# One block for the experts and the last stage: its loads behind a signal of GpSimd, and thirty identity matmuls ahead of the transposes

## The chip, the core and the metric

The kernel runs on one core of a Trainium2 chip. Its time is what the device takes for one execution, in microseconds; lower is better. The core has TensorE (matrix products), VectorE, ScalarE and GpSimd (elementwise work) and SyncE (here it only issues DMAs). The engines run side by side, each through its own list of instructions, and wait for one another on semaphores. TensorE's granted clock is given as a share of 2.4 GHz.

## The reference

Three stages follow one another on 1536 rows of 512 numbers, all in float32:

```python
attn_out = _attn_ref(q, k, v, n_sink, window)      # 2 x 8 heads, 768 positions, 64 wide
x = attn_out.transpose(0, 2, 1, 3).reshape(1536, 512)
...
out = x.copy()                                     # experts: rows with x @ w_skip > 0
for e in range(8):                                 # each such row goes to one of eight
    h = np.maximum(xc[mask] @ w1[e], 0.0)          # w1[e] 512 x 1024
    y[mask] = gate_w[mask, None] * (h @ w2[e])     # w2[e] 1024 x 512
out[do_compute] = xc + y
...
h = x @ w_in                                       # last stage: 512 x 2048
g = (a0 + a1*h + a2*h**2 + a3*h**3) / (1 + |b0|*|h| + |b1|*h**2 + 1e-6)
return g @ w_out                                   # 2048 x 512
```

Which rows go to which expert is known only once the kernel has computed it.

## The kernel before

**Three stages, three blocks.** `attention`, `mixture` (the experts) and `rational` (the last stage) each open a block of their own: in it every engine has one list of instructions, and at its end each engine drains its work and meets the other four before any goes on. Source line L558 is the opening of the experts' tiles and semaphores, and the trace books the end of that block there.

**The experts.** The rows of an expert are gathered in tiles of 128. A loop over four pairs of experts, with a branch for each tile, runs on TensorE, ScalarE and VectorE. For a tile TensorE transposes (L892), multiplies by w1 (L906), and multiplies high and low parts by w2 (L919: 24 products of 128 by 128 with 512 columns, into `route_xT_ps[1]`). VectorE scales the sum and adds the rows (L1093), and GpSimd scatters the tile to `mixed_dram` in DRAM by an indirect DMA (L824). After its last scatter GpSimd waits until all scatters have landed. During the loop ScalarE loads the pieces of w_in and of the first four row blocks of w_out, and ScalarE and VectorE split them in high and low parts (the last low part at L1107). SyncE loads the weights of the experts.

**The last stage.** Rows are worked on in 3 rounds of 512 (four tiles of 128). SyncE loads the first four tiles from `mixed_dram` (L1248; two go into `x2`, two into `den`), then the blocks of w_out (L1253). For each tile TensorE makes four transposes (L1330), ScalarE takes the high part (`x_hi`, L1404), and VectorE the low part (`x_lo`, L1485). When all four high parts of a round are there, TensorE begins `inner`: 12 products with 512 columns for each of 16 chunks of w_in (L1350). Each chunk then goes through ScalarE (L1417 to L1428), GpSimd (L1299, L1301), VectorE (reciprocal L1497, then L1499 and L1502) and ScalarE (`g_hi`, L1445), and `outer` multiplies it by w_out (L1363 to L1370). TensorE runs three chunks ahead with `inner`.

**Warming.** `keep_warm` (L512) is a run of n identity matmuls whose results nobody reads; each is listed as two passes. The last stage has ten of them ahead of the first transpose and two after each of the four:

```python
keep_warm(pe, keep, o_ps[0][:, 0:P], WARM_GATHER)   # 10
for i in range(MT):
    transpose(0, i, True)
    keep_warm(pe, keep, o_ps[0][:, 0:P], WARM_SPLIT) # 2
for c in range(LAG):
    inner(0, c)
```

Two small values are made at the start of the stage, each of one column: `den_bias` by a memset on GpSimd (L1309) and `b1_abs` on ScalarE (L1473). ScalarE's first `x_hi` is queued behind both.

Of the kernel before, what the change touches and what calls it, by code (L numbers as in the profile page):

```python
# [13 lines left out]
P = 128  # L14
# [4 lines left out]
W2_SPLITS = 4  # L19
# [530 lines left out]
def mixture(nc, z, keep, w1, w2, rows_dram, mixed_dram, w_in, w_out):  # L550
# [7 lines left out]
    with ExitStack() as ctx:  # L558
        sb = lambda name, shape, dt=F32: ctx.enter_context(nc.sbuf_tensor(name, shape, dt))
        ps = lambda name, shape, dt=F32: ctx.enter_context(nc.psum_tensor(name, shape, dt))  # L560
        sem = lambda name: ctx.enter_context(nc.semaphore(name))

# [107 lines left out]
        xs_copied = sem("xs_copied")  # L672
        y_stored = sem("y_stored")
        y_free = sem("y_free")
        w1_free = sem("w1_free")
        xT_done = sem("xT_done")
        xT_ready = sem("xT_ready")
# [60 lines left out]
                    last(e, par)  # L738
            return n

        block = ctx.enter_context(nc.Block())

        @block.sync
        def _(sp):
            for credited in (xT_ready, y_ready, y_done):
                sp.sem_inc(credited, 1)
            sp.sem_inc(hT_lo_ready, 2)
            sp.sem_inc(y_free, 2)
            for freed in (*raw_low, out_low):
                sp.sem_inc(freed, 1)  # L750

            load_w2_pieces(sp, z, keep, w2[0], None)
            for e in range(2):
                sp.dma_start(keep.w1_sb[e][:], w1[e].rearrange("(k p) f -> p k f", p=P)).then_inc(keep.w1_loaded[e], 16)
            load_w2_pieces(sp, z, keep, w2[1], 0)

            expert = lambda e: nc.s_assert_within(e, 0, z.E - 1, skip_runtime_bounds_check_because="loaded only where the expert is there")

            def load_w2(e):
                load_w2_pieces(sp, z, keep, w2[bass.ds(expert(e), 1)].rearrange("o f d -> (o f) d"), W2_SPLITS * (e - 1))  # L760

            def load_w1(e, pair, par):

                sp.wait_ge(w1_free, e - 1)
                sp.wait_ge(w1_loaded[par], (pair + 1) * 16)
                sp.dma_start(w1_sb[par][:], w1[bass.ds(expert(e), 1)].rearrange("o (k p) f -> p (o k) f", p=P)).then_inc(w1_loaded[par], 16)

            with sp.Fori(0, z.E // 2) as pair:
                with sp.If(pair > 0):
                    load_w2(pair * 2 + 1)  # L770
                with sp.If(pair < z.E // 2 - 1):
                    load_w1(pair * 2 + 2, pair, 0)
                    load_w2(pair * 2 + 2)
                    load_w1(pair * 2 + 3, pair, 1)

        @block.gpsimd
        def _(pool):
            pool.iota(iota_e[:], [[1, E]], base=0, channel_multiplier=0, allow_small_or_imprecise_dtypes=True).then_inc(iotas, 1)
            pool.iota(edges[:], [[P, TILES + 1]], base=0, channel_multiplier=0, allow_small_or_imprecise_dtypes=True).then_inc(iotas, 1)
            pool.iota(lane_id[:], [[1, P]], base=0, channel_multiplier=0, allow_small_or_imprecise_dtypes=True).then_inc(iotas, 1)  # L780
# [60 lines left out]
            stretch(0)  # L841
            with pool.If(n > 0):
                pool.wait_ge(y_stored, n * 16)

        @block.tensor
        def _(pe):
            def turn_rows(t):

                if t >= 2:
# [75 lines left out]

            tiles(pe, nothing, nothing, body, last, head=first)

        @block.scalar
        def _(act):
            for t in range(T):  # L930
                act.wait_ge(route_xT_done, t + 1)

                if t >= 2:
                    act.wait_ge(scored, t - 1)
                act.activation(route_xT[t % 2][:], route_xT_ps[t % 2][:], ACT.Copy).then_inc(route_xT_copied, 1)

                if t >= T - W2_SPLITS - 2 and t < T - 2:
                    split_w2_high(nc, z, keep, 0, (t - (T - W2_SPLITS - 2),))
            act.wait_ge(below_ready, 1)
            act.activation(weights[:], below[:], ACT.Exp).then_inc(exped, 1)  # L940

            act.wait_ge(keep.rows_stored, 32 * z.B)
            act.wait_ge(slots_done, 1)

            def first(n):
                with act.If(n > 0):
                    act.wait_ge(xT_done, 1)
                    act.activation(xT[:], xT_ps[:], ACT.Copy).then_inc(xT_ready, 1)  # L949

            def start(e, begin):

                act.wait_ge(y_done, 1 + begin)
                split_w2_high(nc, z, keep, e)

            def body(t, n, pair, par, between=nothing, early=nothing, late=nothing):

                act.wait_ge(y_done, 1 + t)
                for half in range(2):
                    act.wait_ge(h_done, t * 2 + half + 1)  # L960
                    f = slice(half * HALF, (half + 1) * HALF)
                    act.activation(hT_hi[:, f, :], h_ps[:, f, :], ACT.Relu).then_inc(hT_hi_ready, 1)
                    if half == 0:
                        early()
                with act.If(t + 1 < n):
                    act.wait_ge(xT_done, t + 2)
                    act.activation(xT[:], xT_ps[:], ACT.Copy).then_inc(xT_ready, 1)
                late()

            def load_raw(pair, par):  # L970

                act.wait_ge(raw_low[par], 1 + pair)
                act.dma_start(w_raw[par][:], w_in[bass.ds(pair * P, P), par * RAW:(par + 1) * RAW]).then_inc(raw_loaded[par], 16)
                if par == 1:
                    act.wait_ge(out_low, 1 + pair)
                    act.dma_start(out_raw[:], w_out[bass.ds(pair * P, P), :]).then_inc(out_loaded, 16)

            def split_high(pair, par):

                c = slice(par * RAW, (par + 1) * RAW)  # L980
                act.wait_ge(raw_loaded[par], (pair + 1) * 16)
                act.activation(keep.w_in_hi[:, bass.ds(pair, 1), c].rearrange("p o f -> p (o f)"), w_raw[par][:], ACT.Copy).then_inc(raw_high[par], 1)
                if par == 1:
                    act.wait_ge(out_loaded, (pair + 1) * 16)
                    act.activation(keep.w_out_early[:, bass.ds(pair, 1), 0].rearrange("p o d -> p (o d)"), out_raw[:], ACT.Copy).then_inc(out_high, 1)

            tiles(act, first, start, body, nothing, early=load_raw, late=split_high)

        @block.vector
        def _(dve):  # L990
            done = [0]

            def step(ins):
# [114 lines left out]

            tiles(dve, first, start, body, nothing, middle, late=split_low)

def rational(nc, z, keep, mixed_dram, w_out, out):

# [3 lines left out]
    NT = MT * P  # L1119
    LAG = 3  # L1120
    C = z.FFC
    WARM_GATHER, WARM_SPLIT = 10, 2
    LAG_G = 1
    DEEP = 4
    HB = 3
# [15 lines left out]
    with ExitStack() as ctx:  # L1141
# [11 lines left out]
        x_hi = sb("x_hi", [P, 2, z.KD, NT], F32R)  # L1153
        x_lo = sb("x_lo", [P, 2, z.KD, NT], F32R)
        coef_sb, coef_loaded = keep.coef_sb, keep.coef_loaded
        b1_abs = sb("b1_abs", [P, 1])
        den_bias = sb("den_bias", [P, 1])
        side = [sb(f"side{i}", [P, NT]) for i in range(2)]
        square = [sb(f"square{i}", [P, NT]) for i in range(2)]
        g = [sb(f"g{i}", [P, NT]) for i in range(DEEP)]  # L1160
# [80 lines left out]

        @block.sync
        def _(sp):

            for stored in o_stored:
                sp.sem_inc(stored, 16)
# [38 lines left out]

        @block.gpsimd
        def _(pool):
            def low_g(n, c):

                pool.wait_ge(g_hi_ready, n + 1)  # L1290
                pool.tensor_tensor(g_lo[c % 2][:], g[c % DEEP][:], g_hi[c % 2][:].bitcast(F32), ALU.subtract).then_inc(g_lo_ready, 1)  # L1291
# [19 lines left out]

        @block.tensor
        def _(pe):
            def transpose(m, i, first=False):

                n = m * MT + i
# [74 lines left out]
            keep_warm(pe, keep, o_ps[0][:, 0:P], WARM_GATHER)  # L1391
            for i in range(MT):
                transpose(0, i, True)
                keep_warm(pe, keep, o_ps[0][:, 0:P], WARM_SPLIT)
            for c in range(LAG):
                inner(0, c)
            rounds(body)

        @block.scalar
        def _(act):  # L1400
            def high_x(m, i):

                act.wait_ge(x2T_done, m * MT + i + 1)
                act.activation(of_round(x_hi, m)[:, :, i * P:(i + 1) * P], turned(m, i), ACT.Copy).then_inc(x_hi_ready, 1)  # L1404
# [74 lines left out]

        @block.vector  # L1480
        def _(dve):
            def low_x(m, i):
                dve.wait_ge(x_hi_ready, m * MT + i + 1)
                tok = slice(i * P, (i + 1) * P)
# [33 lines left out]
def program(nc, q, k, v, v_first, w_route, w1, w2, w_in, w_out, coef, out, n_sink, window):  # L1518
# [4 lines left out]
    with ExitStack() as ctx:  # L1523
# [4 lines left out]
        keep.w1_loaded = [ctx.enter_context(nc.semaphore(f"w1_loaded{i}")) for i in range(2)]  # L1528
        keep.w2_loaded = [ctx.enter_context(nc.semaphore(f"w2_loaded{s}")) for s in range(W2_SPLITS)]
        keep.coef_sb = sb("coef_sb", [P, 6])  # L1530
        keep.coef_loaded = ctx.enter_context(nc.semaphore("coef_loaded"))
        keep.w2_hi_ready = ctx.enter_context(nc.semaphore("w2_hi_ready"))
        keep.w2_lo_ready = ctx.enter_context(nc.semaphore("w2_lo_ready"))
# [2 lines left out]
        keep.w_in_hi, keep.w_in_lo = (keep.work[:, i * z.KD * z.FF:(i + 1) * z.KD * z.FF].rearrange("p (k f) -> p k f", k=z.KD) for i in range(2))  # L1536
        keep.early = sb("early", [P, z.E, z.D], F32R)
        keep.w_out_early = keep.early[:].rearrange("p (c n) d -> p c n d", n=2)
        with ExitStack() as stages:
            own = lambda name, shape, dt=F32: stages.enter_context(nc.sbuf_tensor(name, shape, dt))  # L1540
            keep.slot_token = own("slot_token", [P, z.SLOT_TILES], U32)
# [13 lines left out]
            keep.w2_hi, keep.w2_lo = own("w2_hi", [P, z.FC, z.D], F32R), own("w2_lo", [P, z.FC, z.D], F32R)  # L1555
            keep.xs = own("xs", [P, XS_RING, z.D])
            keep.xs_loaded = ctx.enter_context(nc.semaphore("xs_loaded"))
            mixture(nc, z, keep, w1, w2, rows_dram, mixed_dram, w_in, w_out)
        rational(nc, z, keep, mixed_dram, w_out, out)

# [37 lines left out]
```

## Time and profile before

| | us |
|---|---|
| median of 3 runs | 573.92 |
| the three runs | 572.84, 573.92, 578.25 |
| the profiled execution | 569.62 |
| its span, first to last instruction | 567.2 |
| TensorE busy with matmuls in it | 542.3 (96%) |
| VectorE busy | 397.1 (70%) |
| ScalarE busy | 316.6 (56%) |
| GpSimd busy | 275.2 (49%) |
| mean granted clock of TensorE | 0.985 |

The profiler records one execution; times in it count from its first instruction. Ends of matmuls are modelled and overlap the next one's start, so a busy share of 96% does not say that TensorE works at its peak. The boundary between the experts and the last stage lies at 278 to 292 us, and what follows it takes 275 us.

### The profile page before, as it was taken

To read this page: it belongs to the slowest core of one execution; us is meant where nothing else is said; L and a number is where in the kernel's file an instruction comes from. 1 tells how busy PE (TensorE), PEld (TensorE's weight loads), DVE (VectorE), ACT (ScalarE), POOL (GpSimd) and SP (SyncE) were. 2 spreads that over 40 slices of the span, in tenths; PEclk is the share of its full clock that TensorE was granted. 3 is DMA by queue.
4 is the path that set the end of the run, shared out by engine and by line. 5 is a ranking of instruction groups with operands and counts; after the bars stand their busy time and mean duration, and the time that the engine had idled before them with its cause. 6 is when DMAs were issued, how large, how long until landed. Compare 5 with 4: busy or idle time off the path is not lost. (4 is left out here: it accounts for less than half of the span.)

```text
span 567.2 us, 9107 instructions
## 1 busy us (share of the span) xinstructions
PE 542.3 (96%) x3198; PEld 471.5 (83%) x3199; DVE 397.1 (70%) x419; ACT 316.6 (56%) x558; POOL 275.2 (49%) x232
## 2 busy tenths in 40 slices
PE   8899999989889999999599999999999999999997
PEld 8889999878879999999487888888888888888885
DVE  4978786613615356666419998988888988888885
ACT  6867686616024144655137777557565556665653
POOL 7946552000221111110008998876766676767662
PEclk9999999969999999999989999999999999999999
DMA  9946290039839499997241122001000000100001
GB/s 291 316 175 177 105 277 6 2 135 368 313 106 296 161 324 382 397 396 286 67 149 31 44 82 86 20 1 75 18 20 0 1 1 2 74 1 0 1 1 74
DMA packets 41255, 74.59 MB, mean 131 GB/s; under 512 B 15727, under 2 KB 15727, under 8 KB 41216
## 3 DMA queue, kind: packets, MB, share of 16 engines
q1 hardware_dynamic: 38048, 65.11, 32.8%
q10 hardware_dynamic: 1728, 5.24, 3.0%
q0 software_dynamic: 1440, 3.73, 2.0%
q8 instruction: 23, 0.38, 0.3%
q14 instruction: 16, 0.13, 0.1%
HBM read 63.26 MB, written 11.80 MB: 132 GB/s over the span
## 5 line engine op out<-in xcount | busy, mean ns | idle before, releaser
L1497 DVE RECIPROCAL den<-den 128x512 f32<-128x512 f32 x48 | 160.9, 3351 | 31.2 <-POOL den L1299 31.2
L1299 POOL TENSOR_TENSOR den<-den,side 128x512 f32<-128x512 f32 x47 | 61.0, 1298 | 73.1 <-ACT den L1423 73.1
L1350 PE MATMUL moe_h_ps<-x_hi,work 128*128 128x512 f32 x376 | 94.2, 393 | 0.2 <-ACT x_hi L1404 0.2
L1350 PEld LDWEIGHTS moe_h_ps<-x_hi,work 128*128 128x128 f32 x376 | 70.6, 188 | 16.7 <-ACT x_hi L1404 0.4
L906 PEld LDWEIGHTS logits_ps<-x_tok,w_sb 128*128 128x128 f32 x576 | 65.6, 192 | 1.8 <-issue 1.1
L906 PE MATMUL logits_ps<-x_tok,w_sb 128*128 128x128 f32 x576 | 65.9, 275 | 0.9 <-ACT x_tok L949 0.9
L1301 POOL TENSOR_TENSOR g<-g,square 128x512 f32<-128x512 f32 x48 | 62.5, 1302 | 5.1 <-ACT g L1428 5.1
L1417 ACT ACTIVATE square<-moe_h_ps 128x512 f32<-128x512 f32 x47 | 28.1, 597 | 61.5 <-PE moe_h_ps L1350 61.5
L1291 POOL TENSOR_TENSOR g_lo<-g,g_hi 128x512 fp32r<-128x512 f32 x47 | 60.9, 1296 | 0.1
L1369 PE MATMUL o_ps<-w_out_hi,g_hi 128*128 128x512 f32 x144 | 58.0, 403 | 0.3 <-ACT g_hi L1445 0.3
L1370 PE MATMUL o_ps<-w_out_lo,g_hi 128*128 128x512 f32 x144 | 56.7, 394 | 0.0
L547 DVE TENSOR_TENSOR w_lo<-w_raw,w_hi 128x1024 fp32r<-128x1024 f32 x32 | 37.9, 1220 | 25.2 <-ACT w_hi L538 25.2
L1350 PE MATMUL moe_h_ps<-x_lo,work 128*128 128x512 f32 x188 | 50.2, 389 | 0.0
L1445 ACT ACTIVATE g_hi<-g 128x512 fp32r<-128x512 f32 x48 | 30.5, 636 | 28.8 <-DVE g L1502 21.9
L335 PEld LDWEIGHTS out_ps<-v_sb,probsT 128*128 128x128 f32 x336 | 39.3, 192 | 5.2 <-issue 4.5
L335 PE MATMUL out_ps<-v_sb,probsT 128*128 128x66 f32 x336 | 42.3, 278 | 0.0
L1350 PEld LDWEIGHTS moe_h_ps<-x_lo,work 128*128 128x128 f32 x188 | 35.3, 188 | 7.3
L538 ACT ACTIVATE w_hi<-w_raw 128x1024 fp32r<-128x1024 f32 x32 | 31.6, 1046 | 17.1 <-PE route_xT_ps L919 14.2
L1363 PE MATMUL o_ps<-w_out_hi,g_lo 128*128 128x512 f32 x144 | 41.0, 396 | 0.0
L393 ACT ACTIVATE probs<-probs,neg_max 128x260 f32<-128x260 f32 (+2 forms) x96 | 39.1, 480 | 1.7 <-DVE neg_max L453 1.7
L517 POOL DMA_INDIRECT xs<-rows_dram,slot_token x9 | 9.4, 1045 | 63.1 <-DVE x_tok L1093 49.2
L235 POOL TENSOR_TENSOR work<-k_raw,work 128x1024 fp32r<-128x1024 f32 x11 | 26.0, 2365 | 27.8 <-DVE work L488 24.5
(185 smaller groups left out, 1040.9 us busy)
## 6 DMA issues: line engine op xcount, KB each, us to landing
w_raw<-in_w SPq DMA_DIRECT2D x32, 512.0 KB, 7.7
w_sb<-in_w SPq DMA_DIRECT2D x8, 2048.0 KB, 12.2
k_raw<-in_k SPq DMA_DIRECT2D x12, 512.0 KB, 4.4
q_raw<-in_q SPq DMA_DIRECT2D x12, 512.0 KB, 4.5
x_tok<-in_w_in ACTq DMA_DIRECT2D x8, 512.0 KB, 6.4
v_sb<-in_v SPq DMA_DIRECT2D x4, 768.0 KB, 6.3
rows_dram<-x_tok SPq DMA_DIRECT2D x2, 1536.0 KB, 6.0
mixed_dram<-x_tok SPq DMA_DIRECT2D x2, 1536.0 KB, 10.8
```

Source lines behind the costliest of these rows:

```text
L335: mm = pe.matmul(sums_ps[:, h, :], probsT[j % 2][:, h, side, :], v_sb[g][:, i - 1 + side, h, :], start=i < 2 and side == (1 if i == 0 else ...
L393: act.activation(row, row, ACT.Exp, bias=neg_max[j % 2][:, h:h + 1], scale=1.0).then_inc(exped, 1)
L547: nc.vector.tensor_tensor(keep.w2_lo[:, f, :], keep.w2_raw[:, f, :], keep.w2_hi[:, f, :].bitcast(F32), ALU.subtract).then_inc(keep.w2_lo_r ...
L906: mm = pe.matmul(h_ps[:, f, :], w1_sb[par][:, k, f * P:(f + 1) * P], xT[:, k, :], start=k == 0, stop=k == z.KD - 1)
L1291: pool.tensor_tensor(g_lo[c % 2][:], g[c % DEEP][:], g_hi[c % 2][:].bitcast(F32), ALU.subtract).then_inc(g_lo_ready, 1)
L1299: pool.tensor_tensor(den[d][:], den[d][:], side[c % 2][:], ALU.add).then_inc(den_ready, 1)
L1301: pool.tensor_tensor(g[d][:], g[d][:], square[c % 2][:], ALU.mult).then_inc(num2_ready, 1)
L1350: mm = pe.matmul(bank(n), w[:, k, f], x[:, k, :], start=part == 0 and k == 0, stop=part == len(parts) - 1 and k == z.KD - 1)
L1363: return pe.matmul(o_ps[i][:], g_lo[c % 2][:, tok(i)], w_high(c), start=False, stop=c == C - 1)
L1369: pe.matmul(o_ps[i][:], g_hi[c % 2][:, tok(i)], w_high(c), start=c == 0, stop=False)
L1370: pe.matmul(o_ps[i][:], g_hi[c % 2][:, tok(i)], w_low(c), start=False, stop=False)
L1497: nc.vector.reciprocal(den[d][:], den[d][:]).then_inc(inv_ready, 1)
```

## The change

The experts' stage opens no block of its own any more. `mixture` returns its five lists of instructions, and `rational` runs each at the head of the same engine's list in its own block, so no engine drains or meets the others between the two stages. The order that the block's end gave is now given by semaphores: SyncE waits until the experts' weights have been loaded and split (six waits) and for a new signal, `all_stored`, which GpSimd gives once all scatters have landed; only then come its increments and the loads of the last stage. The semaphores of the experts live as long as the program, and `b1_abs` and `den_bias` have a place of their own, outside the memory that the two stages share. TensorE has 30 identity matmuls ahead of the first transpose in place of 10, and none between the transposes.

```diff
@@ mixture
-        sem = lambda name: ctx.enter_context(nc.semaphore(name))
+        sem = lambda name: keep.signals.enter_context(nc.semaphore(name))
...
+        all_stored = sem("all_stored")
...
-        block = ctx.enter_context(nc.Block())
-
-        @block.sync
-        def _(sp):
+        stage = Kept()
+
+        def sync(sp):
...
+            for loaded in w1_loaded:
+                sp.wait_ge(loaded, 16 * z.E // 2)
+            sp.wait_ge(w2_lo_ready, W2_SPLITS * z.E)
+            for freed in (*raw_low, out_low):
+                sp.wait_ge(freed, 1 + z.E // 2)
+            sp.wait_ge(all_stored, 1)
+
-        @block.gpsimd
-        def _(pool):
+        def gpsimd(pool):
...
             stretch(0)
             with pool.If(n > 0):
                 pool.wait_ge(y_stored, n * 16)
-
-        @block.tensor
-        def _(pe):
+            pool.sem_inc(all_stored, 1)
+
+        def tensor(pe):
...
+        stage.sync, stage.gpsimd, stage.tensor, stage.scalar, stage.vector = sync, gpsimd, tensor, scalar, vector
+        return stage
@@ rational
-    WARM_GATHER, WARM_SPLIT = 10, 2
+    WARM_GATHER = 30
...
-        b1_abs = sb("b1_abs", [P, 1])
-        den_bias = sb("den_bias", [P, 1])
+        b1_abs, den_bias = keep.b1_abs, keep.den_bias
...
         @block.sync
         def _(sp):
+            ahead.sync(sp)
...
         @block.gpsimd
         def _(pool):
+            ahead.gpsimd(pool)
...
         @block.tensor
         def _(pe):
+            ahead.tensor(pe)
...
             keep_warm(pe, keep, o_ps[0][:, 0:P], WARM_GATHER)
             for i in range(MT):
                 transpose(0, i, True)
-                keep_warm(pe, keep, o_ps[0][:, 0:P], WARM_SPLIT)
...
         @block.scalar
         def _(act):
+            ahead.scalar(act)
...
         @block.vector
         def _(dve):
+            ahead.vector(dve)
@@ program
+        keep.b1_abs, keep.den_bias = sb("b1_abs", [P, 1]), sb("den_bias", [P, 1])
...
+        keep.signals = ctx
...
-            mixture(nc, z, keep, w1, w2, rows_dram, mixed_dram, w_in, w_out)
-        rational(nc, z, keep, mixed_dram, w_out, out)
+            stage = mixture(nc, z, keep, w1, w2, rows_dram, mixed_dram, w_in, w_out)
+        rational(nc, z, keep, stage, mixed_dram, w_out, out)
```

## Rows read from the trace of the kernel before

**Rows 1.** Windows, 340 us to the end: length, busy us (instructions) by engine, clock.

```profile
core 0: us, PE busy (x) PEld busy (x) DVE busy (x) ACT busy (x) POOL busy (x), PEclk, DMA share, GB/s
340.00:567.00 227.00, 223.78 (x979) 181.34 (x977) 191.02 (x129) 134.19 (x217) 153.83 (x122) 1.00 0.07 24
```

**Rows 2.** Chain of waits around the boundary: start, us, engine, tile, line.

```profile
284.44 4.19 PE o_ps L512 x20
288.63 0.44 PE moe_h_ps L1330 x4
289.07 0.45 PE o_ps L512 x4
```

**Rows 3.** Timeline of all engines, 275 to 305 us.

```profile
275.24 0.69 DVE L1107 TENSOR_TENSOR early<-x_tok,early 128x512 f32 x1
...
277.29 0.40 PE L919 MATMUL route_xT_ps<-w_hi,hT_lo 128*128 128x512 f32 x1
278.18 0.75 DVE L1093 SCALAR_TENSOR_TENSOR x_tok<-route_xT_ps,slot_gate,xs 128x512 f32 x1 [2.26 <-PE route_xT_ps L919]
279.81 0.98 POOL L824 DMA_INDIRECT mixed_dram<-x_tok,slot_home  x1 [11.68 <-DVE x_tok L1093]
284.40 0.10 POOL L1309 MEMSET den_bias<- 128x1 f32 x1 [3.61 <-POOLq L558]
...
284.67 0.83 SPq L1248 DMA_DIRECT2D x<-mixed_dram  x2
...
291.12 0.60 PE L1330 MATMUL x2T_ps<-ident,den 128*128 128x128 f32 x4
...
292.41 2.11 PE L1350 MATMUL moe_h_ps<-x_hi,work 128*128 128x512 f32 x8 [0.24 <-ACT x_hi L1404]
...
295.26 1.98 PE L1350 MATMUL moe_h_ps<-x_hi,work 128*128 128x512 f32 x8
...
304.25 0.50 PE L1369 MATMUL o_ps<-early,g_hi 128*128 128x512 f32 x1 [0.67 <-ACT g_hi L1445]
```

**Rows 4.** DMA issues, 279 to 281 us: median us to landing last.

```profile
mixed_dram<-x_tok,slot_home POOLq DMA_INDIRECT x1, 2.6
```

**Rows 5.** Line L558, the block's end: ns min/median/max, first and last start in us.

```profile
L558 POOLq EVENT_SEMAPHORE  x2: 17/17/17, 284.2 to 284.3; - x2
L558 SPq DRAIN  x1: 7/7/7, 261.1 to 261.1; - x1
...
L558 PEldq DRAIN  x1: 3347/3347/3347, 274.4 to 274.4; - x1
...
L558 POOLq DRAIN  x1: 1546/1546/1546, 282.6 to 282.6; - x1
```

**Rows 6.** Line L1248, the first loads of the last stage.

```profile
L1248 SPq DMA_DIRECT2D x<-mixed_dram x2: 349/388/427, 284.7 to 285.1; - x2
L1248 SPq DMA_DIRECT2D den<-mixed_dram x2: 425/428/432, 285.5 to 286.0; - x2
...
DMA to landing us min/median/max: 2.4/3.6/4.8
```

**Rows 7.** Timeline of TensorE, 145 to 160 us.

```profile
145.55 4.66 PE L512 MATMUL route_xT_ps<-ident 128*128 128x128 f32 x40
...
152.73 3.82 PE L512 MATMUL route_xT_ps<-ident 128*128 128x128 f32 x32
158.35 0.66 PE L892 MATMUL route_xT_ps<-ident,x_tok 128*128 128x128 f32 x4 [1.81 <-DVE x_tok L1059]
159.88 7.41 PE L906 MATMUL logits_ps<-x_tok,w_sb 128*128 128x128 f32 x64 [0.88 <-ACT x_tok L949]
```

**Rows 8.** Windows with the granted clock (the 1.00, 0.69, 0.61 ahead of the last two numbers).

```profile
117.00:118.00 1.00, 1.00 (x7) 0.81 (x5) 0.46 (x2) 0.00 (x0) 0.00 (x0) 0.69 0.00 0
...
156.00:160.00 4.00, 1.31 (x10) 0.89 (x10) 0.43 (x1) 0.60 (x1) 1.01 (x1) 1.00 0.24 66
...
281.00:282.00 1.00, 0.00 (x0) 0.00 (x0) 0.00 (x0) 0.00 (x0) 0.00 (x0) 0.61 0.40 154
...
287.00:288.00 1.00, 1.00 (x7) 1.00 (x7) 0.00 (x0) 0.00 (x0) 0.00 (x0) 0.50 1.20 223
288.00:289.00 1.00, 1.00 (x10) 1.00 (x10) 0.00 (x0) 0.00 (x0) 0.00 (x0) 0.98 0.71 252
```

More of the change, by code:

```diff
@@ L926, in _, with scalar @@
             tiles(pe, nothing, nothing, body, last, head=first)
-        @block.scalar
-        def _(act):
+        def scalar(act):
             for t in range(T):
@@ L987, in _, with vector @@
             tiles(act, first, start, body, nothing, early=load_raw, late=split_high)
-        @block.vector
-        def _(dve):
+        def vector(dve):
             done = [0]
@@ L1109, in _, with rational @@
             tiles(dve, first, start, body, nothing, middle, late=split_low)
-def rational(nc, z, keep, mixed_dram, w_out, out):
+        stage.sync, stage.gpsimd, stage.tensor, stage.scalar, stage.vector = sync, gpsimd, tensor, scalar, vector
+        return stage
+def rational(nc, z, keep, ahead, mixed_dram, w_out, out):
     MT = 4
```

## The prediction

> **What bounds the kernel now.** First the page's shares and the windows of the last two thirds: from 340 us to the end TensorE is busy 223.78 of 227 us at the full granted clock [rows 1]. Nothing in that stretch changes, so the edit can only move the moment at which it begins. The chain of waits says what sets that moment [rows 2]: twenty passes of identity matmuls from 284.44, the four transposes with four more passes after each of the first three, one high half of x on ScalarE, the first product at 292.41, and then ScalarE, GpSimd and VectorE in turn up to the first g_hi at 304.2. TensorE idles 0.67 us before L1369 at 304.25 [rows 3] and hardly at all after that, so a shift of the first product reaches the end one for one, and TensorE's own three further products have 0.67 us to spare.
>
> What holds those identities back is in the timeline of the boundary [rows 3]. TensorE's last matmul of the experts starts at 277.29 and ends at 277.69; VectorE writes the last tile until 278.93; GpSimd issues the last scatter at 279.81. That scatter lands 2.6 us later, at 282.4 [rows 4]. The rows of the block's end, L558, show the rest [rows 5]: SyncE stands there from 261.1, TensorE's sequencer from 274.4, and GpSimd, the last, begins its drain at 282.6 and needs 1.546 us; the semaphores follow at 284.2 to 284.3. SyncE then passes four increments and issues the first load at 284.67.
>
> **The loads.** Removed are the drain and the meeting of the five engines. The signal is given where the drain begins, 282.6. The step from one engine's semaphore to another's lies between 284.2 and 284.3, so I take 0.1 for GpSimd to SyncE, and SyncE's own 0.35 from its release to the first issue (284.3 to 284.67) stays, since the four increments still come ahead of the loads. First issue: 282.6 + 0.1 + 0.25 to 0.35 = 283.0, which is 1.7 earlier (bounds 0.1, if the signal has to sit through the drain all the same, and 1.8). The loads took 2.4 us for the first and 4.8 for the last, which was issued at 286.0 [rows 6]; they share the queue with the same two loads of w_out, so I keep these. Landings: first 284.67 + 2.4 - 1.7 = 285.4, last 286.0 + 4.8 - 1.7 = 289.1.
>
> On this drain the Trainium skill, VectorE: DVE Perf Modes, section The DRAIN you can't avoid, speaks against the change: it puts the drains that frame a program at about 12 ns on all engines. By it the 1.5 us would be something else that GpSimd does, which a signal could also have to wait for; the loads would then come 0.1 to 0.2 earlier. The row disagrees for GpSimd (1546 ns) and agrees for SyncE alone (7 ns).
>
> **SyncE's seven new waits.** Behind them stand only its increments, these loads and those of w_out; the four transposes wait for them. Six of the seven are for work done by 275.93, VectorE's last low half of w_out [rows 3], 6.5 us ahead of the seventh, so they cost nothing. If the experts' last splits came later than the scatter, they would cost what they were late.
>
> **What moves ahead.** ScalarE's |b1|, one column, runs as soon as ScalarE is through with the experts; GpSimd's memset, also one column (0.10 us, at 284.40 now), comes right behind the signal, near 282.8, and is covered by the 2.4 us of the first load [rows 3]. The place of the two one-column tiles and the longer life of the semaphores issue nothing: zero.
>
> **The identities.** Thirty matmuls are sixty passes, since ten are listed as twenty. TensorE's sequencer was through with the experts at 274.4, 3.3 us ahead of its array, so they should follow the last matmul without a break, at 277.5. Forty passes at granted clock 1.00 took 4.66 us [rows 7], 0.116 each, and four take 0.45 in the chain [rows 2], 0.112; sixty are 6.7 to 7.0, so TensorE is through at 284.2 to 284.5, a microsecond ahead of the first load. They are off the path. Eight of the old eighteen go from between the transposes, six of them on the path: twelve passes, 3 x 0.45 = 1.35 us.
>
> **The transposes.** Transposes 0 and 1 start on their loads, from 285.4 on. The third's load lands by 288.6 (issued at 285.5 with the last's 4.8, less 1.7), the fourth's at 289.1. Now transpose 3 starts at 291.12, 0.3 after its load, held by TensorE's order; then its load alone holds it. From its start to the first product is 292.41 - 291.12 = 1.29 [rows 3]. So the first product can start at 289.1 + 0.1 + 1.29 = 290.5: 1.9 earlier (bounds 1.7 and 2.1). Of the two savings the 1.7 of the loads is nearly all; the 1.35 of identities only frees TensorE to wait for a load.
>
> **The clock.** This is what the identities between the transposes now buy. The array works until 284.2, then has 16 transposes of 0.11 us, 1.76 us, in the 6.3 us up to 290.5. The trace has three stretches to compare [rows 8]. With nothing to do from 277.69 to 284.44, TensorE lost its full clock in the microsecond after 281 (granted 0.61 as a mean over it; the two levels are 2.4 and 1.2 GHz), and the identities ran at 0.50 until 288.0. From the end of the identities at 156.5 to 159.88 TensorE had four transposes and 1.81 and 0.88 us of nothing [rows 7], and the clock stayed at 1.00. In the microsecond after 117 it fell to 0.69 while TensorE was listed as busy throughout. The new stretch is nearly as long as the first of these and almost twice the second, and the third says that a busy TensorE alone doesn't hold the clock, so I take a fall, near 288; unknown is for how long. Bounds: nothing, and all of the first product, whose twelve matmuls take 2.85 us (292.41 to 295.26) and would take twice that, with 0.44 more for transpose 3: 3.3 us. For my value I take as long a slow stretch of work as now (284.44 to 288.0, 3.6 us), from transpose 2 at 288.5 to 292.1. Transpose 3 costs 0.44 more, the first product starts at 290.9, and the 1.2 us until 292.1 do half their work, 0.6 lost. Price 1.05.
>
> [...]
>
> **Sum.** -1.9 + 1.05 = -0.85 us. The profiled execution took 569.62, 2.4 more than its span of 567.2; it would become 568.8. It lies 4.3 below the median of the three runs, 573.92, on which the forecast is put: 573.1.
>
> **Rivals.**
> The clock holds (as at 156.5, whose work was thinner). Then the whole 1.9 stays: 572.0.
> The clock falls and comes back late, which ends on the other side. The place is the first product; the price is up to 3.3 against the 1.9, so +1.4: 575.3. It decides from the point where more than six of the twelve matmuls run at 1.2 GHz (1.9 - 0.44 = 1.46, at 0.237 each). For it: the transposes leave holes of up to 2 us, while the work ahead of the rise at 288.0 had none. Against it: that work was itself of passes no longer than a transpose's.
> The change doesn't bring the loads forward, because what the drain shows is work that the signal waits for too. Loads 0.1 earlier; the last transpose would still be held by its load at 290.7, the first product 0.3 earlier, less the clock's 1.05: +0.75, 574.7. Against it: the wait for the scatter ended ahead of the drain, and a signal isn't a drain.
> The identities start late or slow. If TensorE reached them only after 281.4, at half rate, sixty passes at 0.21 (twenty took 4.19 [rows 2]) are 12.6 us, to 294.0, against 288.6 for transpose 0 in the chain [rows 2]: +5.4, 579.3. Against it: the 3.3 us by which the sequencer ran ahead.
>
> **How the numbers follow.** Clock falls for a while, 573.1: 0.45. Clock holds, 572.0: 0.28. Late return, 575.3: 0.14. Loads not earlier, 574.7: 0.08. Identities late, 579.3: 0.05. The range takes in all but the last. Its lower end is 568.8, the forecast on the level of the profiled execution, since this program has run there; its upper end 576.4, the late return plus the 1.1 by which the two nearest of the three runs differ. A measurement of this kernel tells about 1%, 5.7 us, from no change. No case reaches that either way, the last comes near it; I leave 0.04 for faster and 0.05 for slower, and 0.91 between.
>
> **What would show it.** In the profile of the changed kernel: no L558 row between the experts and the last stage; the first load at 283.0, 0.6 after the scatter lands; sixty passes from 277.5 to 284.3 with no idle time before them; transposes at the landing of each load, with idle time before the third; the granted clock between 284 and 293, and the first product near 290.9. The prediction is wrong if GpSimd's signal or SyncE's issue comes later than 283.3, if the identities start after 278.5, or if TensorE, once at the first g_hi, has idle time that it does not have now.

## The result, and the profile after

| | before | after |
|---|---|---|
| median, us (4 runs each) | 573.62 | 567.40 |
| lowest and highest | 572.84, 578.25 | 564.72, 568.22 |
| the profiled execution | 569.62 | 568.04 |
| its span | 567.2 | 566.3 |
| mean granted clock | 0.985 | 0.982 |

The ratio is 0.9888 (95%: 0.9848 to 0.9928): by that ratio 6.4 us faster, 4.1 to 8.7. The forecast was 573.1 with a range down to 568.8, so the time lies outside it, and a gain of 1% or more had been given a chance of 0.04.

The boundary first. This is the timeline of the changed kernel, all engines, from the experts' last product on (start, duration, engine, line; in brackets the idle time ahead and what ended it):

```profile
280.99 0.40 PE L927 MATMUL route_xT_ps<-w_hi,hT_lo 128*128 128x512 f32 x1
...
281.23 6.86 PE L512 MATMUL o_ps<-ident 128*128 128x128 f32 x60
...
283.51 0.98 POOL L832 DMA_INDIRECT mixed_dram<-x_tok,slot_home  x1 [11.67 <-DVE x_tok L1099]
286.67 0.10 POOL L1320 MEMSET den_bias<- 128x1 f32 x1 [2.18 <-DMA mixed_dram<-x_tok,slot_home]
286.94 0.82 SPq L1257 DMA_DIRECT2D x<-mixed_dram  x2
287.81 0.90 SPq L1257 DMA_DIRECT2D den<-mixed_dram  x2
...
289.62 1.32 PE L1343 MATMUL moe_h_ps<-ident,x 128*128 128x128 f32 x8 [1.53 <-DMA x<-mixed_dram]
...
291.77 0.66 PE L1343 MATMUL moe_h_ps<-ident,den 128*128 128x128 f32 x4 [0.83 <-DMA den<-mixed_dram]
...
292.56 0.66 PE L1343 MATMUL x2T_ps<-ident,den 128*128 128x128 f32 x4
...
293.90 3.68 PE L1363 MATMUL moe_h_ps<-x_hi,work 128*128 128x512 f32 x8 [0.69 <-ACT x_hi L1418]
...
298.35 2.00 PE L1363 MATMUL moe_h_ps<-x_hi,work 128*128 128x512 f32 x8
```

Set beside [rows 3], this is what the forecast had described: the sixty passes follow the last product with no idle time, GpSimd goes on as soon as its scatter has landed, and TensorE waits for the loads ahead of the first and third transposes. From the experts' last product to the first product of the last stage it is now 293.90 - 280.99 = 12.91 us, against 292.41 - 277.29 = 15.11 before. The first product itself is longer, 298.35 - 293.90 = 4.45 against 2.85 [rows 3], and the windows (busy us and instructions by engine, granted clock, DMA) say why:

```profile
core 0: us, PE busy (x) PEld busy (x) DVE busy (x) ACT busy (x) POOL busy (x), PEclk, DMA share, GB/s
284.00:288.00 4.00, 4.00 (x37) 3.89 (x35) 0.00 (x0) 0.00 (x0) 0.59 (x2) 1.00 0.18 45
...
292.00:294.00 2.00, 1.18 (x9) 0.71 (x7) 1.20 (x3) 1.19 (x2) 0.00 (x0) 1.00 0.77 266
294.00:295.00 1.00, 1.00 (x3) 0.81 (x4) 0.57 (x1) 0.00 (x0) 0.00 (x0) 0.50 0.85 231
...
298.00:299.00 1.00, 1.00 (x6) 0.82 (x5) 0.00 (x0) 0.46 (x1) 0.00 (x0) 1.00 0.00 0
```

The clock holds through the identities and the transposes and falls just as the first product begins. So far -2.2 and +1.6: by the boundary alone the change would be worth 0.6 us. The rest lies where the forecast said that nothing changes. TensorE's timeline at the two ends of the last stage's outer part, from the first product with g_hi to the last product:

```profile
307.35 0.50 PE L1382 MATMUL o_ps<-early,g_hi 128*128 128x512 f32 x1 [0.66 <-ACT g_hi L1459]
...
562.75 0.39 PE L1376 MATMUL o_ps<-w_out_hi,g_lo 128*128 128x512 f32 x1
```

The same of the kernel before, whose first row is the last of [rows 3]:

```profile
563.71 0.40 PE L1363 MATMUL o_ps<-w_out_hi,g_lo 128*128 128x512 f32 x1
```

That is 255.41 us against 259.46 (304.25 to 563.71): 4.05 less for the same instructions, with TensorE idle for 0.33 us of it before and 0.66 after. The gain is no event but grows with every chunk: measured at the first outer product of each, it is 0.34 us after 6 of the 48 chunks, 1.18 after 15, 2.26 after 27 and 3.86 after 42. What differs is the distance from one product to the next. One outer part in the kernel before, then one in the changed kernel:

```profile
430.16 0.39 PE L1370 MATMUL o_ps<-w_out_lo,g_hi 128*128 128x512 f32 x1
430.39 0.40 PE L1369 MATMUL o_ps<-w_out_hi,g_hi 128*128 128x512 f32 x1
430.63 0.39 PE L1370 MATMUL o_ps<-w_out_lo,g_hi 128*128 128x512 f32 x1
430.86 1.09 PE L1363 MATMUL o_ps<-w_out_hi,g_lo 128*128 128x512 f32 x4
```

```profile
431.61 0.39 PE L1382 MATMUL o_ps<-w_out_hi,g_hi 128*128 128x512 f32 x1
431.83 0.39 PE L1383 MATMUL o_ps<-w_out_lo,g_hi 128*128 128x512 f32 x1
432.06 1.07 PE L1376 MATMUL o_ps<-w_out_hi,g_lo 128*128 128x512 f32 x4
```

Starts lie 0.23 to 0.24 apart before and 0.22 to 0.23 after. Over all of the stretch from 345 us on, the medians in the kernel before are 0.236 for w_out_hi with g_hi, 0.231 for w_out_lo with g_hi, and 0.229 to 0.237 for g_lo, whose four products of one outer part alternate though they read the same tiles; the first six inner products after an outer part take 0.228 to 0.236; the rest, x_lo among them, take 0.227. In the changed kernel all take 0.226 to 0.228. At the granted clock of 1.00 in both, a product of the same shape has become up to 4% shorter.

Why then do the spans of the two profiled executions differ by 0.9 only? The changed kernel's execution reached the experts' last product at 280.99, the other at 277.29: 3.7 us later, in stages whose instructions the change leaves as they were. -2.2 + 1.6 - 4.05 + 3.7 = -0.95. Over the 14 profiles taken here the second stage's first routing transpose started anywhere from 122.9 to 127.5 us, whatever the kernel, so a stage is compared from its own start and the whole by the medians.

### The profile page after: what moved, and what is told of

The parts are those of the page before. It is cut to its first block, busy times and chain, and to the rows that moved or that the text cites. A ratio compares the mean times of both kernels' runs of the same rounds, so it can differ in the third digit from the quotient of the medians.

```text
span 566.3 us, 9148 instructions
## 1 busy us (share of the span) xinstructions
PE 544.8 (96%) x3222; PEld 476.9 (84%) x3223; DVE 397.6 (70%) x419; ACT 316.7 (56%) x558; POOL 274.2 (48%) x232
## 4 chain that ended last, share of the span: by engine, by line
PE 65%; DVE 4%; DMA 4%; ACT 1%; issue 1%; POOL 0%; SPq 0%; POOLq 0%; DVEq 0%
PE moe_h_ps L1363 21%; PE logits_ps L914 11%; PE route_xT_ps L927 9%; PE o_ps L1382 7%; PE o_ps L1376 7%; PE o_ps L1383 7%; DMA w_raw<-in_w 2%; DVE den L1513 2%; DMA den<-mixed_dram 1%; PE x2T_ps L1343 1%; PE route_xT_ps L900 1%; PE logits_ps L868 1%; DMA xs<-rows_dram,slot_token 1%; DMA mixed_dram<-x_tok,slot_home 1%; POOL den L1310 0%
## 5 line engine op out<-in xcount | busy, mean ns | idle before, releaser
L1382 PE MATMUL o_ps<-w_out_hi,g_hi 128*128 128x512 f32 x144 | 56.8, 395 | 0.7 <-ACT g_hi L1459 0.7
L383 ACT ACTIVATE probsT<-probsT_ps 128x512 f32<-128x512 f32 (+1 forms) x48 | 24.5, 559 | 28.1 <-PE probsT_ps L312 28.0
```

What stands on the lines that cost most here:

```text
L1382: pe.matmul(o_ps[i][:], g_hi[c % 2][:, tok(i)], w_high(c), start=c == 0, stop=False)
```

## The experiments

```
            w_out early   w_out high    g_hi[0]    mod 2048: w_out, g
before          82688        99072      217920        768, 832
after           82752        99136      217920        832, 832
```

So the theory was place: an outer product is faster when TensorE's weights (g) lie at a certain distance from the operand that streams past them (w_out). The rivals: the merge of the blocks (fewer semaphores or queues in play, another order), the identities, and a plain shift of all addresses. The boundary is from the experts' last product to the first product of the last stage; each ratio is to executions of the kernel before that were timed beside it (medians of 572.6 to 573.6), and a single run stands without an interval.

| run | outer part, us | boundary, us | median, us | ratio (95%) |
|---|---|---|---|---|
| before | 259.46 | 15.11 | | |
| after | 255.41 | 12.91 | 567.40 | 0.9888 (0.9848 to 0.9928) |
| e1, place alone | 255.44 | 15.30 | 567.52 | 0.9917 (0.9887 to 0.9946) |
| e2, change without the place | 259.45 | 13.16 | 570.59 | 0.9948 (0.9917 to 0.9979) |
| e3, all moved by 64 | 259.47 | 15.15 | 573.67 | 0.9991 (0.9959 to 1.0023) |
| e4, change, more identities | 255.39 | 12.88 | 565.26 | 0.9892 (0.9836 to 0.9948) |
| e5, side to g_lo 64 lower | 255.53 | 16.25 | 568.62 | 0.9922 (0.9885 to 0.9959) |
| e6, e1 with g 64 away | 259.49 | 16.41 | 574.05 | 1.0023 (0.9989 to 1.0056) |
| e7, e1 with g 2048 away | 255.36 | 15.59 | 569.68 | 0.9965 (0.9931 to 0.9999) |
| e8, change, identities as before | 255.38 | 13.93 | 566.83 | 0.9895 (0.9861 to 0.9930) |
| e9, e1 with g_lo alone 64 away | 257.53 | 15.32 | 571.62 | single run |
| e10, e1 with g 128 away | 259.86 | 15.45 | 574.86 | single run |
| e11, e1 with g 32 away | 258.73 | 15.98 | 573.40 | single run |
| e12, identities alone | 259.49 | 18.76 | 576.99 | 1.0068 (1.0019 to 1.0117) |

**e1: the kernel before with nothing but the place.**

```diff
@@ rational
-        b1_abs = sb("b1_abs", [P, 1])
-        den_bias = sb("den_bias", [P, 1])
+        b1_abs, den_bias = keep.b1_abs, keep.den_bias
@@ program
+        keep.b1_abs, keep.den_bias = sb("b1_abs", [P, 1]), sb("den_bias", [P, 1])
```

> The kernel before, with only the two one-column tiles moved to the place that the change gives them: w_in, w_out, x_hi and x_lo then lie 64 bytes higher, side, square, g, den, g_hi and g_lo where they were. Theory A (the place of the operands relative to each other sets how fast TensorE's products follow one another): the 575 products of the outer part start every 0.227 us in place of 0.232 to 0.236, from the first product of the last stage to TensorE's last it is 267.5 to 269 us in place of 271.3, and the time falls by 3 to 4 us. Theory B (it is the merged lists of instructions that make the last stage faster): interval 0.232 to 0.236, 271.3 us, time unchanged. Theory C (it was the run, not the kernel): the kernel before beside it shows 0.227 as well.

The outer part, in TensorE's timeline, is 561.45 - 306.01 = 255.44:

```profile
306.01 0.50 PE L1368 MATMUL o_ps<-early,g_hi 128*128 128x512 f32 x1 [0.68 <-ACT g_hi L1444]
...
561.45 0.39 PE L1362 MATMUL o_ps<-w_out_hi,g_lo 128*128 128x512 f32 x1
```

The whole gain of the stage is there, with the old blocks and the old identities. The time falls by 4.7 us (3.1 to 6.5 by the interval).

**e2: the change with every address as before.** Both values lie in spare columns of a tile that the kernel has, and two unused tiles keep their old places filled.

```diff
@@ program, from after
-        keep.coef_sb = sb("coef_sb", [P, 6])
-        keep.b1_abs, keep.den_bias = sb("b1_abs", [P, 1]), sb("den_bias", [P, 1])
+        keep.coef_sb = sb("coef_sb", [P, 8])
+        keep.b1_abs, keep.den_bias = keep.coef_sb[:, 6:7], keep.coef_sb[:, 7:8]
...
@@ rational
+        held_b1, held_bias = sb("held_b1", [P, 1]), sb("held_bias", [P, 1])
```

> The changed kernel with every tile at the address that it had before (the two one-column values in spare columns of the coefficients' tile). Theory A: the boundary as in the changed kernel (last product of the experts to first of the last stage 12.9 us), but the last stage back at 271 us with intervals of 0.232 to 0.236: 3 to 4 us slower than the changed kernel, 2 us faster than before. Theory B: as fast as the changed kernel, 6 us faster than before.

The timeline of TensorE once more, for the two ends of the boundary and of the outer part, and below it the window ahead of the first product:

```profile
282.76 0.39 PE L927 MATMUL route_xT_ps<-w_hi,hT_lo 128*128 128x512 f32 x1
...
295.93 2.14 PE L1364 MATMUL moe_h_ps<-x_hi,work 128*128 128x512 f32 x8 [0.69 <-ACT x_hi L1419]
...
307.82 0.50 PE L1383 MATMUL o_ps<-early,g_hi 128*128 128x512 f32 x1 [0.68 <-ACT g_hi L1460]
...
567.27 0.39 PE L1377 MATMUL o_ps<-w_out_hi,g_lo 128*128 128x512 f32 x1
```

```profile
290.00:296.00 6.00, 2.66 (x17) 1.75 (x17) 2.08 (x4) 2.32 (x4) 0.00 (x0) 1.00 0.81 269
```

The outer part is back at 259.45 and the boundary is short, so place and the rest of the change are two separate effects. The clock stays at 1.00, and the first product takes 2.89: the code of the boundary is that of the changed kernel, whose clock fell there. The change without the place is worth 3.0 us (1.2 to 4.8).

**e3 and e5: which move counts.** e3 puts 64 bytes ahead of everything, so that nothing moves against anything else; e5 leaves w_in, w_out and x where they were and lets `side` to `g_lo` down by 64.

```diff
@@ program, e3
+        moved = [sb(f"moved{i}", [P, 1]) for i in range(2)]
@@ program, e5: a wider coef_sb holds the two values, the two tiles of the last stage go
+        keep.b1_abs, keep.den_bias = keep.coef_sb[:, 6:7], keep.coef_sb[:, 7:8]
```

> The kernel before with 64 bytes put ahead of all large tiles, so that w_in, w_out and x lie where the changed kernel has them and g, g_hi and g_lo lie 64 bytes higher too. If in theory A the place relative to g_hi and g_lo counts: as before, 0.232 to 0.236 and 271.3 us, no change of time. If the address of w_out by itself counts: 0.227, and 3 to 4 us faster. Theory B: no change.

> The kernel before with the two one-column values in spare columns of the coefficients' tile and nothing in their old place: w_in, w_out and x lie where they did, side, square, g, den, g_hi and g_lo 64 bytes lower. The place of the two groups relative to each other is that of the changed kernel, by the other way round. Theory A (the relative place counts): outer part 255.4 us, products every 0.227 us, 3 to 4 us faster than before. If it was the address of w_out and x itself, together with that of g: 259.5 us, no change.

The first outer and last product of e3, then of e5:

```profile
310.18 0.50 PE L1369 MATMUL o_ps<-early,g_hi 128*128 128x512 f32 x1 [0.68 <-ACT g_hi L1445]
...
569.65 0.39 PE L1363 MATMUL o_ps<-w_out_hi,g_lo 128*128 128x512 f32 x1
```

```profile
309.57 0.50 PE L1368 MATMUL o_ps<-early,g_hi 128*128 128x512 f32 x1 [0.67 <-ACT g_hi L1444]
...
565.10 0.40 PE L1362 MATMUL o_ps<-w_out_hi,g_lo 128*128 128x512 f32 x1
```

259.47 and 255.53: it isn't the address but the distance. Either side may move.

**e6 and e7: which distance, and does it repeat.** Both start from e1.

```diff
@@ rational, e6, ahead of g_hi
+        apart = sb("apart", [P, 16])
@@ rational, e7: apart ahead of side, and ahead of g_hi
+        rest = sb("rest", [P, 496])
```

> The kernel with the two tiles' place changed alone, which was fast, with 64 bytes put between den and g_hi, so that g_hi and g_lo alone lie 64 bytes higher. Theory A1 (TensorE's two streams hinder each other: the weights from g_hi and g_lo, the moving columns from w_out): the outer part goes back to 259.5 us. Theory A2 (what the other engines write, side to den, hinders TensorE's reads): it stays at 255.4 us.

> The same fast kernel with 64 bytes put ahead of side and 1984 bytes ahead of g_hi, so that side, square, g and den lie 64 bytes higher and g_hi and g_lo 2048 bytes higher. Theory A1: 255.4 us, if places repeat every 2048 bytes (all these tiles are 2048 bytes wide). Theory A2: back to 259.5 us, and the products of the inner part with x_hi at 0.231 us in place of 0.227.

The first outer and last product of e6, then of e7:

```profile
305.52 0.50 PE L1369 MATMUL o_ps<-early,g_hi 128*128 128x512 f32 x1 [0.68 <-ACT g_hi L1445]
...
565.00 0.39 PE L1363 MATMUL o_ps<-w_out_hi,g_lo 128*128 128x512 f32 x1
```

```profile
308.75 0.50 PE L1370 MATMUL o_ps<-early,g_hi 128*128 128x512 f32 x1 [0.67 <-ACT g_hi L1446]
...
564.11 0.39 PE L1364 MATMUL o_ps<-w_out_hi,g_lo 128*128 128x512 f32 x1
```

With g alone moved by 64 bytes all is lost again (259.49); with 2048 between, and `side` to `den` 64 away, it is fast (255.36). The tiles from `side` to `den`, which in this stretch ScalarE, VectorE and GpSimd alone read, play no part at that distance. e7's time gained only 2.0 us (0.1 to 3.9), less than its stage; whether the two kilobytes cost something elsewhere was not pursued.

**e9, e10, e11: one operand, and other distances.** One timed execution of each, so only the stage is read.

```diff
@@ rational, from e1: ahead of g_lo (e9), ahead of g_hi (e10, e11)
+        apart = sb("apart", [P, 16])     # e9
+        apart = sb("apart", [P, 32])     # e10
+        apart = sb("apart", [P, 8])      # e11
```

> The fast kernel with the two tiles' place changed alone, with 64 bytes between g_hi and g_lo, so that only g_lo lies 64 bytes higher. Theory A1 (a product is slowed by its own two operands' places): the outer products with g_lo start every 0.233 us, those with g_hi every 0.227; the outer part about 1.2 us longer than 255.4. For the first six products of an inner part, which were slow (0.231 to 0.236) where g_hi and g_lo lay apart and have neither as an operand: if what ScalarE writes to g_hi slows them, 0.227; if what GpSimd writes to g_lo does, 0.231.

> The same fast kernel with 128 bytes ahead of g_hi in place of none. If only the same place within 2048 bytes is fast: 259.5 us in the outer part, products every 0.231 to 0.236. If a distance of 64 was an unlucky one: 255.4 us.

> The same with 32 bytes ahead of g_hi. If the hindrance goes by pieces of 64 bytes: 255.4 us, as with none; if every distance but none is slow: 257 to 259.5 us.

The first outer and last product of e9:

```profile
308.79 0.50 PE L1369 MATMUL o_ps<-early,g_hi 128*128 128x512 f32 x1 [0.67 <-ACT g_hi L1445]
...
566.32 0.40 PE L1363 MATMUL o_ps<-w_out_hi,g_lo 128*128 128x512 f32 x1
```

The groups by line of e9, TensorE, 345 to 560 us (count, busy us, mean ns of one, a modelled duration that is longer than the distance between two, idle time ahead):

```profile
L1369 PE MATMUL o_ps<-w_out_hi,g_hi 128*128 128x512 f32 x125 | 49.2, 393 | 0.0
...
L1363 PE MATMUL o_ps<-w_out_hi,g_lo 128*128 128x512 f32 x128 | 36.0, 395 | 0.0
```

The same two groups in the kernel before, and in the changed one:

```profile
L1369 PE MATMUL o_ps<-w_out_hi,g_hi 128*128 128x512 f32 x126 | 50.6, 401 | 0.0
...
L1363 PE MATMUL o_ps<-w_out_hi,g_lo 128*128 128x512 f32 x127 | 35.8, 396 | 0.0
```

```profile
L1382 PE MATMUL o_ps<-w_out_hi,g_hi 128*128 128x512 f32 x129 | 50.8, 394 | 0.7 <-ACT g_hi L1459 0.7
...
L1376 PE MATMUL o_ps<-w_out_hi,g_lo 128*128 128x512 f32 x128 | 35.2, 389 | 0.0
```

e9 is the mixture that a rule of operand pairs asks for: its g_hi products are those of the changed kernel, its g_lo products those of the kernel before, and the stage lies midway (257.53). With 32 bytes the stage takes 258.73, with 64 it is 259.5, with 128 it is 259.86: over these three no step, but a slope that levels off.

One thing in e9 doesn't fit a rule of a product's own two operands. The first six inner products after an outer part are slow as well (medians 0.228 to 0.236), though their weights are w_in, their moving operand is x_hi, and only g_lo had been moved. The six behind them are at 0.227. Which inner products are slow moves with the distance: with 32 bytes it is the first after an outer part (0.231) and the last ahead of one (0.235), with 64 the first six. With them the outer part of e9 is 2.1 us longer than 255.4, where 1.2 had been expected.

The expectation of e9 took 0.231 for these six as a sign that GpSimd's writes of g_lo slow them. The traces speak against that: between 345 and 560 us such a write falls beside 4 of 304 products with x_hi in e9, and beside none in the kernel before. e1, which is fast, shows the same distances where no g is read yet: from the first product after TensorE's wait at 294.15 on they are 0.338, 0.231, 0.236, 0.228, 0.233 and 0.230, and then 0.227. So the six may be the way back to 0.227 after a disturbed stretch; no run tests that.

**e4, e8, e12: the identities.** e4 is the change with 38 in place of 30, and with 5, 2 and 4 after transposes 1 to 3 (counted from 0); e8 has the old 10 and 2; e12 is the kernel before with 30 and none between.

```diff
@@ rational, e4
+    WARM_GATHER, WARM_BETWEEN = 38, (0, 5, 2, 4)
+                keep_warm(pe, keep, o_ps[0][:, 0:P], WARM_BETWEEN[i])
@@ rational, e8
+    WARM_GATHER, WARM_SPLIT = 10, 2
+                keep_warm(pe, keep, o_ps[0][:, 0:P], WARM_SPLIT)
@@ rational, e12, from before
-    WARM_GATHER, WARM_SPLIT = 10, 2
+    WARM_GATHER = 30
-                keep_warm(pe, keep, o_ps[0][:, 0:P], WARM_SPLIT)
```

> The changed kernel with 38 identity matmuls ahead of the transposes in place of 30, and 5, 2 and 4 after transposes 1, 2 and 3, to fill TensorE's waits for the loads. Theory D (the clock falls because TensorE waits for loads): granted clock 1.00 from the experts to the end, the twelve first products 2.8 us in place of 4.4, time 1 to 1.6 us below the changed kernel; the first product itself no more than 0.2 later. If the fall doesn't matter because something else is late: same time as the changed kernel.

> The changed kernel with the identities as they were: ten ahead of the transposes and two after each. Theory D (thirty ahead only shorten the wait in which the clock falls): TensorE is idle for 5.5 us ahead of the first load, the clock falls near that load, transposes and part of the first products at half rate; the first product 0.4 to 0.9 later than in the changed kernel, the time 0 to 1 us above it. If the identities carry the gain of the boundary: 2 us slower than the changed kernel.

> The kernel before with thirty identity matmuls ahead of the transposes and none between, and nothing else changed. By my working of the prediction the sixty passes begin where TensorE leaves the block's end, near 284.4, 3.6 us of them at half rate (17 passes), the other 43 at 0.112: until 292.9. The first product then starts near 295.5, 18.2 us after the last product of the experts in place of 15.1: 3 us slower than before. If loads or the clock set the boundary and not TensorE's order: no change.

Windows around the boundary, of e4 and then of e8:

```profile
278.00:291.00 13.00, 13.00 (x115) 12.88 (x114) 2.63 (x4) 2.02 (x4) 1.08 (x2) 1.00 0.43 137
```

```profile
290.00:293.00 3.00, 2.63 (x13) 2.63 (x14) 0.69 (x1) 0.60 (x1) 0.00 (x0) 0.50 0.94 277
```

e4 leaves no idle time, keeps the clock at 1.00, and has the first product after 12.88 us and through in 2.86. Its span is the shortest of all profiled executions (562.1 us), but its ratio is that of the change, so the 1 to 1.6 us that were expected of it are not shown. In e8 TensorE stands idle for 5.85 us ahead of the first transpose, the clock is at half from 286.6 to 293.4, the transposes run at half rate, and the first product starts after 13.93, a microsecond later than in the change where 0.4 to 0.9 had been expected; it is at full clock then (2.84), so the two arrangements pay for the clock at different places, 1.0 and 1.6. The times of the three can't be told apart.

e12's timeline of TensorE shows what the thirty identities are without the merge:

```profile
285.51 8.93 PE L512 MATMUL o_ps<-ident 128*128 128x128 f32 x60 [6.75 <-PEq L558]
294.28 1.04 PE L1330 MATMUL moe_h_ps<-ident,x 128*128 128x128 f32 x8
...
297.12 1.20 PE L1350 MATMUL moe_h_ps<-x_hi,work 128*128 128x512 f32 x4 [0.93 <-ACT x_hi L1403]
```

Behind the block's end they start after 6.75 us of idle time and lie on the path: the boundary grows from 15.11 to 18.76, and the time by 3.9 us (1.1 to 6.7).

## Why the prediction was wrong, point by point

**The step that failed** is "The place of the two one-column tiles and the longer life of the semaphores issue nothing: zero", and with it "Nothing in that stretch changes, so the edit can only move the moment at which it begins". They issue nothing, and that is still where most of the gain is: e1, which has only the place, takes 4.0 us out of the outer part and 4.7 of the time; e2, which has all but the place, leaves the outer part at 259.45. The forecast had rightly read TensorE as busy through the stretch [rows 1], and had then taken its rate for given. That the busy groups had unlike distances for products of one shape (0.236, 0.231, 0.227, at a clock of 1.00) stood in the trace of before and was not read, and none of the signs of being wrong that the forecast named watches it.

How far the cause is shown: that the distance of g from the tiles w_in, w_out and x decides is shown, by moving either side (e1, e5), both (e3), g alone (e6) and g_lo alone (e9), and by the repeat after 2048 bytes (e7). That w_out is the one of the three that counts is argued, from what an outer product reads: no run moved w_out against w_in or x. Writes of g by the other engines don't make the difference: in the kernel before, between 345 and 560 us, ScalarE's write of g_hi falls beside 3 of 468 outer products, and those with GpSimd's write of g_lo beside them have the same mean distance as others of their kind, within 0.0006 us. What in the chip does it is not shown. That weights being read and an operand streaming past get in each other's way would fit the outer products, and the Trainium skill, TensorE: Matmul & The Clock Gate, section Step-by-step: what each phase is for, speaks against it: it gives the two reads a port each, so that loading weights takes nothing from the running product. By that the two reads could not hinder each other; the 4.05 us show that the place matters, and not by which way. The six slow inner products, which read neither g_hi nor g_lo, stay open.

**The loads.** Right. The first load is issued at 286.94, 0.6 after the scatter's landing (283.51 + 2.85 = 286.36) as forecast; that it isn't 283.0 is the 3.7 us by which this execution came later to the boundary. From the last product to the first issue it is 5.95 us against 7.38 [rows 3], 1.4 less and not 1.7, because this scatter took 2.85 and not 2.6 [rows 4]; the last load landed after 4.2 and not 4.8 [rows 6], which gave that back. So the 1546 ns of GpSimd's drain [rows 5] were no work that a signal must wait for, and the rival "doesn't bring the loads forward" falls. (The forecast had set this drain beside drains that frame a program; it stands at the end of a block inside one.) The sum for the boundary was -1.9, and -2.2 was measured; with separate blocks the boundary was 15.11 to 16.41 us in the nine profiles with the old identities, with the lists merged and 30 or 38 identities it was 12.88 to 13.16.

**The identities.** Sixty passes from 281.23 without idle time, 6.86 us for 6.7 to 7.0 forecast. The rival "start late" did not come true, and e12 puts its price at 3.7 us in the boundary where 5.4 had been reckoned: the passes took 8.93 us and not 12.6, since the clock, at 0.50 when they began, was at 1.00 from 290 on.

**The clock.** Right in kind: the likeliest case, a fall for a while, is what the profile of the change shows, at 1.6 us where 1.05 was taken, because the fall came at 294.0 and not near 288, so that all of its 3.4 us lay on the first product. But it is no property of the code: e2 runs the same boundary and keeps its clock. The Trainium skill, TensorE: Matmul & The Clock Gate, section Loop structure matters more than you think, tells of a long wait for a transfer ahead of every matmul, after which TensorE runs at half rate. Here the waits for loads were 1.53 and 0.83 us in the run with a fall and 1.31, 1.16 and 0.34 us in e2 without one, so no run here tests it. "Clock holds" and "falls for a while" are two draws of one kernel, and that the profile of the change drew the likelier of the two was luck.

**The sum.** -0.85 was forecast for the whole. Without the place the change gave -3.0 (e2, 1.2 to 4.8 less), so -0.85 lies just outside and the -1.9 of "clock holds" inside. The place adds the rest. e1 and e2 together would make -7.7; the change itself made -6.4, within its interval.

## What to carry to other kernels

A tile that is added or moved moves all tiles behind it; where TensorE is the bound, compare the distance between the starts of its products, kind by kind, before and after, even if the edit issues nothing there. If products of one shape at one clock have unlike distances, that may be time to be had: here 64 bytes of place, and no instruction, were worth 4.7 us (3.1 to 6.5), against 3.0 (1.2 to 4.8) for the reordering that the edit was about. And a rewrite that moves tiles is best timed twice, once with every address kept (as e2), or its gain goes to the wrong cause.

## What the runs showed of the hardware

An outer product of 128 by 128 with 512 columns takes 0.227 us from start to start when g and w_out begin at the same place modulo 2048 bytes of a partition (after, e1, e5, e7), and 0.229 to 0.237 when g lies 64 bytes further (before, e2, e3, e6); the stretch of 255.4 us grows to 258.7 at 32 bytes, 259.5 at 64 and 259.9 at 128. The four row tiles of one outer part read their weights from 0, 512, 1024 and 1536 bytes behind the start of g, and in the changed kernel the medians of all twelve products are 0.226 to 0.227, so the fast place comes again after 512 bytes at the latest. Other distances were not tried, and whether the two operands must be of these types or shapes neither. The granted clock at one and the same piece of code differs from run to run: at the first product of the last stage it was 0.50 in the changed kernel and 1.00 in e2.
